# The order of one pair's work on TensorE: the back of P*V right behind its front, the ninth chunk's scores with the seventh's and eighth's

## What was changed

The back of P*V of pair p goes from step p+1 (behind the first four score chunks) to the end of step p, right behind the front. The scores of the ninth chunk (j = 8) go from behind the turns 6, 7 to in front of them, together with chunks 6 and 7. The orders on the other engines and all waits stay.

```diff
-            def step(it, s, before, more):
-
-                for gs, js in (((0, 1), (0, 1, 2, 3)), ((2, 3), (4, 5)), ((4, 5), (6, 7)), ((6, 7), (8,))):
+            def step(it, s, more):
+
+                for gs, js in (((0, 1), (0, 1, 2, 3)), ((2, 3), (4, 5)), ((4, 5), (6, 7, 8)), ((6, 7), ())):
                     for g in gs:
                         turn(it, s, g)
                     for j in js if more else ():
                         scores(*ahead(it, s, 1), j)
-                    if gs[0] == (0 if more else 2) and before:
-                        weigh_back(*before)
                     if gs[0] == (2 if more else 0):
                         turn_inverses(it, s, more)
                 weigh_front(it, s)
+                weigh_back(it, s)
...
-            step(0, 0, None, True)
-            for pair in range(1, PAIRS):
-                step(*divmod(pair, 2), divmod(pair - 1, 2), pair < PAIRS - 1)
-            weigh_back(PAIRS // 2 - 1, 1)
+            for pair in range(PAIRS):
+                step(*divmod(pair, 2), pair < PAIRS - 1)
```

## The computation

```python
# attention: 4 batches x 8 heads, 576 positions, head size 64, mask by blocks of 64
scores = scale * np.matmul(q, k.transpose(0, 1, 3, 2))
mask = block_i >= block_j
attn = softmax(np.where(mask, scores, -1e9))
x = np.matmul(attn, v)                       # -> (4, 576, 512)
# then a gated channel block (k = relu(xk @ w_k), out = sigmoid(xr @ w_r) * (k*k @ w_v))
# then a token-mixing block and a channel block with residuals
```

## Baseline

| | |
|---|---|
| median of 3 runs | 802.96 us |
| the profiled execution | 802.75 us, span 801.0 us |
| PE busy (matmul) | 787.1 us, 98% of the span |
| DVE, ACT, POOL busy | 342.7, 261.0, 223.1 us |
| L392 turns, x400 | 57.4 us, idle before 2.7 us |
| L861 copies of turned blocks, x128 | 57.1 us, idle before 6.4 us |
| L838 exponentials, x144 | 75.3 us, idle before 31.3 us |
| granted TensorE clock | 1.00 |

### Profiler output for the unedited kernel

How to read it: one execution, slowest core, us unless ns; L and a number is a source line. 1 busy time by engine, 2 the same in 40 slices (tenths; PEclk the granted TensorE clock), 3 DMA queues, 4 the chain that set the end, 5 groups by cost and what they waited for, 6 DMA issues and landing times.

```text
span 801.0 us, 14227 instructions
## 1 busy us (share of the span) xinstructions
PE 787.1 (98%) x5056; PEld 690.0 (86%) x5056; DVE 342.7 (43%) x657; ACT 261.0 (33%) x660; POOL 223.1 (28%) x170
## 2 busy tenths in 40 slices
PE   8999999989999999999999999999999999999998
PEld 5555555559898989898989989999999999999998
DVE  4666666865554545454571542212312123121211
ACT  6778877763232232323114212201102011020110
POOL 3444444544444444434357900000000000000000
PEclk9999999999999999999999999999999999999999
DMA  7555555312000000000044000000000000000001
GB/s 250 177 183 182 185 185 185 94 48 88 2 0 0 0 0 0 0 0 0 0 157 158 1 0 0 1 1 39 0 15 25 0 39 0 23 17 0 40 0 39
DMA packets 26220, 42.68 MB, mean 53 GB/s; under 512 B 3664, under 2 KB 15184, under 8 KB 26192
## 3 DMA queue, kind: packets, MB, share of 16 engines
q1 hardware_dynamic: 26192, 42.29, 16.0%
HBM read 37.49 MB, written 4.79 MB: 53 GB/s over the span
## 4 chain that ended last, share of the span: by engine, by line
PE 91%; DVE 5%; issue 2%; ACT 2%; DVEq 0%; POOL 0%; ACTq 0%
PE PS L350 74%; PE PS L392 5%; PE PS L375 5%; PE PS L432 3%; DVE XSL L757 1%; PE PS L532 1%; PE PS L418 1%; DVE NMAX L588 1%; ACT PT L861 1%; PE PS L455 1%; PE PS L405 1%; ACT PR L838 1%; DVE XSH L755 1%; DVE XU L642 0%; DVE RB L670 0%
## 5 line engine op out<-in xcount | busy, mean ns | idle before, releaser
L956 ACT ACTIVATE HH<-PS 128x384 fp32r<-128x384 f32 x72 | 35.4, 492 | 239.1 <-PE PS L350 239.1
L350 PE MATMUL PS<-UH,C_HI 128*128 128x384 f32 x288 | 96.2, 334 | 0.0
L350 PE MATMUL PS<-UL,C_HI 128*128 128x384 f32 x288 | 96.2, 334 | 0.0
L350 PE MATMUL PS<-UH,C_LO 128*128 128x384 f32 x288 | 96.2, 334 | 0.0
L350 PE MATMUL PS<-HH,C_LO 128*128 128x384 f32 x288 | 96.2, 334 | 0.0
L350 PE MATMUL PS<-HH,C_HI 128*128 128x384 f32 x288 | 96.2, 334 | 0.0
L350 PE MATMUL PS<-HL,C_HI 128*128 128x384 f32 x288 | 96.2, 334 | 0.0
L804 DVE SCALAR_TENSOR_TENSOR HL<-PS,HH 128x384 fp32r<-128x384 f32 x72 | 40.2, 558 | 120.1 <-ACT HH L956 120.1
L838 ACT ACTIVATE PR<-PS,NMAX 128x64 f32<-128x64 f32 (+2 forms) x144 | 75.3, 530 | 31.3 <-DVE NMAX L588 26.5
L588 DVE TENSOR_REDUCE NMAX<-PS 128x1 f32<-128x64 f32 (+2 forms) x144 | 64.4, 484 | 45.9 <-PE PS L375 45.8
L962 POOL TENSOR_TENSOR XL<-RB,XH 128x384 fp32r<-128x384 f32 x48 | 51.8, 1097 | 68.4 <-ACT XH L875 68.4
(11 more groups left out here) (101 smaller groups left out, 1538.2 us busy)
## 6 DMA issues: line engine op xcount, KB each, us to landing
KR<-in_kT SPq DMA_DIRECT2D x15, 576.0 KB, 5.8
C_RAW<-in_w_c SPq DMA_DIRECT2D x2, 3072.0 KB, 10.5
QR<-in_qT SPq DMA_DIRECT2D x16, 320.0 KB, 6.0
SPREAD<-inverse SPq DMA_DIRECT2D x32, 144.0 KB, 3.1
VB<-in_v SPq DMA_DIRECT2D x16, 256.0 KB, 2.7
out<-XU SPq DMA_DIRECT2D x5, 768.0 KB, 3.3
WKR_RAW<-in_w_kr SPq DMA_DIRECT2D x8, 384.0 KB, 3.7
WV_RAW<-in_w_v SPq DMA_DIRECT2D x8, 256.0 KB, 4.1
```

Of the source, the lines that this page charges most:

```text
L350: last = nc.tensor.matmul(o, a, b, start=start and i == 0, stop=stop and i == n - 1)
L956: nc.scalar.activation(HH[:, f, :], PS[:, f % 3, 0:TILE], ACT.Relu).then_inc(h_hi, 1)
```

## Forecast, written ahead of the run

TensorE, without visible rest but tied to chains on other engines, was to bound attention; the loop's pieces made 10.31 us a pair, 0.14 above 10.17. Thirteen steps gave +1.9 us, the last two zero: 804.7 us, range 801.0 to 807.5.

## On the chip

The kernel now needs 0.63% more time.

The changed kernel takes 808.14 us (median of 4 runs, 807.89 to 808.26) against 802.75 us for the kernel before on the same chip: ratio 1.0063, 95% interval 1.005 to 1.0075, so 5.4 us slower. The profiled execution has a span of 806.2 us, 5.2 us more than before. The granted TensorE clock is 0.999 as against 1.000, and the instructions are as many as before.

The account below looks back on a forecast made before the run.

Parts of the forecast that it names:

- a loop through the other engines: Attention pair: the back needs the last turned block copied, behind the eighth chunk's exponential and late scores; 10.31 us a pair.
- the wait put at about 0.3 us: On TensorE, before the back of P*V: waiting about 0.3 us for the copy of the last turned block.
- A slower kernel: Whole kernel: slower by over 0.2%, chance 0.45; within 0.2% had 0.33, faster by over 0.2% had 0.22.
- the 0.14 us a pair: Attention pair: the new loop of 10.31 us exceeds the 10.17 us before by 0.14 us.
- TensorE's own order gets shorter: TensorE in the attention part: its own work shortens because two changes of work fall away; no separate size given.
- strongest opposite case: Chain 0.25 us shorter than its pieces' sum, TensorE alone sets the pair at about 10.05 us; 801.2 us, no own chance.
- the size of the loop: Attention pair, from first turns to the next first turns: pieces and handovers summed to 10.31 us.
- first scores to the end of the front's scaling: Loop piece from TensorE's first scores to the end of VectorE's scaling of the front: 2.49 us.
- handover: Passing between engines: estimated 0.15 us after the front's scaling and 0.1 us after the copies.
- late scores to the end of the copies: Loop piece from the late scores to the end of the two copies of turned blocks: 3.95 us.
- the back, to the next first turns: Last loop piece, the back of P*V on TensorE at the end of its own pair: 1.5 us.
- leaving them at zero: Last two steps: no change, as later first turns of the last pair are offset by the back no longer standing between.

## Review

### Why the prediction had the direction right and the size wrong

**The main cause.** The kernel became 5.4 us slower because the back of P*V (the second part of a pair's product with the values) now stands behind the copy of its own last turned blocks, and this copy stands behind the exponential of the eighth chunk of the next pair, whose scores are made late in the same step. So TensorE waits in every pair, the pair goes from 10.17 to 10.61 us on average, and the feed-forward blocks start at 181.50 us and no longer at 176.23. Moving the back alone took 809.2 us, as slow as the whole change; moving the ninth chunk's scores alone took 801.7 us, against 802.3 for the kernel before on the same chip. With the copies put in front of that exponential, the changed order took 798.9 us and a pair 9.96 us; the same move in the kernel before brought only 2.3 us.

**Why the cover was not paid back.** The change takes the back out of one place, where it covered VectorE's work, and puts it into another. Before, the back (1.57 us from its start to the next work) stood between a pair's first scores and the turn of the inverses. That stretch was 3.99 us in one kind of pair (113.93 to 117.92) and 4.12 in the other (103.69 to 107.81). Without the back it didn't fall by 1.57 us: in the first kind it fell by 1.35 to 2.64 us (118.84 to 121.48), in the other by 1.23 to 2.89 us (108.06 to 110.95), since VectorE's scaling of the front ends it there. Behind the copies, the back adds its 1.57 us and 0.17 us of handover: before, the first turns started 0.02 us before the second copy had ended (113.15 and 113.17), and now the back starts 0.15 us after it. So 1.74 us was added and 1.23 to 1.35 taken away, 0.39 to 0.51 us a pair; measured, the two kinds of pair grew by 0.41 and 0.49 us.

**What was right.** The prediction said that the back would close a loop through the other engines, with the last copied block as the wait and the late scores as its beginning. The chain after shows just that (late scores at 112.35, end of the copies at 116.32, the back at 116.46 us); the wait put at about 0.3 us shows as 0.39 and 0.47. A slower kernel was given 0.45, more than either other outcome, and it came by the mechanism that was named; but the 0.14 us a pair that it rested on was smaller than the 0.30 us by which the loop was mis-sized. It said too that TensorE's own order gets shorter. With the wait removed the pair is 9.96 us, less than before, which fits its strongest opposite case (TensorE alone sets the pair, at 10.05 us); but TensorE still waits for VectorE's scaling there, up to 0.4 us in every second pair.

**The step that failed: the size of the loop, 10.31 us instead of 10.61.** It was summed from the rows of one pair and set against 10.17 us, the average of two kinds of pair. Term by term, with the measured values of the two kinds:

| term of the sum | predicted, us | measured, us |
|---|---|---|
| first turns to first scores | 0.78 | 0.80, 0.81 |
| first scores to the end of the front's scaling | 2.49 | 2.74, 2.49 |
| handover | 0.15 | 0.15, 0.15 |
| turn of the inverses to late scores | 1.34 | 1.33, 1.33 |
| late scores to the end of the copies | 3.95 | 4.04, 3.95 |
| handover | 0.10 | 0.14, 0.15 |
| the back, to the next first turns | 1.50 | 1.57, 1.57 |
| pair | 10.31 | 10.77, 10.45 |

In the kind that was read, all terms of the chain through other engines held within 0.05 us, the two handovers too, which were estimates without a row. The kinds differ in how VectorE scales the front: in two instructions in the one that was read, in one instruction in the other. But the kind that was read is the shorter one before the change as well, 10.04 us against 10.28; set against its own kind, the same sum would have made 0.27 us of loss and not 0.14. The other kind is 0.25 us longer in the scaling: there the instruction starts 0.39 us after VectorE is free (the trace calls it issue). The trace of the kernel before has it too, in the pair ahead of the one that was read:

```profile
103.69 0.88 PE L375 MATMUL PS<-KS,QS 64*64 64x64 f32 x16
...
107.03 0.56 DVE L628 TENSOR_TENSOR XU<-PS,SPREAD 128x384 f32 x1 [0.39 <-issue]
...
107.51 0.15 DVE L633 TENSOR_TENSOR XU<-PS,SPREAD 128x2 f32 x1
...
107.81 0.38 PE L405 MATMUL PS<-IDF,RINV 128*9 128x128 f32 x2
```

There the scaling ended 0.15 us before the turn of the inverses (107.66 and 107.81), so this stretch had nothing to spare even with the back in it. Averaged, the longer scaling is 0.125 of the 0.30 us missed. The back gives 0.07: it was put at 1.50 us, the time of its weight loads, where its row shows 1.64 and it takes 1.57 to the start of the next work. The rest is 0.045 each in the copies and the last handover, and 0.015 in the small pieces.

The 0.14 us forecast a pair were 0.44 measured. Over thirteen steps that makes 1.9 us forecast and about 5.8 measured for the steady part; the feed-forward blocks start 5.3 us later, so the first and last pairs together give half a microsecond back, and leaving them at zero was not what failed.

**What the loss isn't.** It isn't the wait for the front's scaling by itself: with the copies put in front of the exponential this wait stayed, 2.0 us in five pairs, and the kernel was faster than before. With the turn of the inverses behind the turns 4 and 5 the wait vanished and the kernel still took 809.3 us, because those turns then waited up to 0.4 us for the copies of groups 2 and 3. And it isn't the grouping of the scores, which alone took 801.7 us.

**What stays open.** Which of the two orders is better once the copies come first: 0.9959 (0.9946 to 0.9972) for the new one and 0.9971 (0.9961 to 0.9981) for the old one, each against the kernel before, overlap. The back alone in its new place with the copies first wasn't tried. What delays the scaling by 0.39 us in one kind of pair wasn't tried either.

### What to carry to other kernels

Before moving a block of work on an engine that looks full, write down what it waits for in its new place, and where that stands in the order of the engine that makes it; a copy behind an unrelated exponential cost 0.65 us a pair here, and moving the copy cost nothing. Work that covers a chain on other engines can be taken from there only as far as that chain is shorter than the stretch: 1.23 to 1.35 of 1.57 us here. Sum a loop over all its kinds of steps, set each against the same kind before the change, and take each piece from start to start and not from an instruction's busy time.

### What was unexpected on the hardware

A break between two runs of matmuls cost more than the wait that the trace puts to it. In the changed kernel the back of P*V showed 0.39 and 0.47 us of idle time before it, waiting for a copy. From the start of the front, which stands ahead of it, to the next first turns it took 126.91 + 1.57 - 125.01 = 3.47 and 118.03 - 114.48 = 3.55 us with the break. With the copies moved forward, and so without the break, it took 112.45 - 109.59 = 2.86 us. The difference of 0.6 to 0.7 us is also what the pair gained. Without the break the back starts 0.17 us before the front's end by the trace (110.94 against 109.59 + 1.52), and the back itself takes 0.06 us less to the next work; these two and the idle time shown make up the difference. The ends of pipelined matmuls are modelled in the trace, so its idle time is a lower bound here.
